# Finer attention steps between expert pieces, single plane loads and earlier x reloads in a fused attention and expert kernel

## What was changed

In the attention work a level becomes two steps (the scaling, then the masked copy), the state recurrence becomes four steps of two links each, and the diagonal is a step of its own; a tile's gate preparation moves to the end of the tile before. The table of distances is new. In the first two expert steps of a visit no attention step is put in, until the sums of the visit before are taken (`hold`). The six plane loads of a later tile, issued together before, are issued one for each attention step, and the order in a unit is f, k, q where it was f, q, k. x is asked for in step 0 or 1 of a visit, or at the end of the visit before where the next pass begins, instead of step 3. The buffer for the weighted sums has three slots instead of two. Ahead of all other TensorE work stand ten products of zeros, 128x128 by 128x512 in float32, and a memset for them is the second instruction of VectorE. The product of the last two weight matrices is spread by a table.

```diff
-    PIECES_AFTER = [{"prepare": 4, "level": 3, "turn_k": 2, "update": 1, "state": 8, "y": 2, "tile": 6}] * 2 + [
-        {"prepare": 9, "level": 8, "turn_k": 6, "update": 6, "state": 12, "y": 8, "tile": 8}] * (NT - 2)
+    PIECES_AFTER = [{"level": 1, "selected": 3, "turn_k": 1, "update": 1, "state": 1, "diag": 2, "y": 2, "tile": 5}] * 2 + [
+        {"level": 3, "selected": 4, "turn_k": 4, "update": 3, "state": 3, "diag": 3, "y": 6, "tile": 6}] * (NT - 2)
+    STATE_PARTS = 4
+    WARM = 10
+    W34_AFTER_PART = {6: 2, 7: 1, 8: 2, 9: 1, 10: 2, 11: 1, 12: 2, 13: 1, 14: 3, 15: 1, 16: 2, 17: 1, 18: 1, 19: 5, 20: 3}
...
-        weighted = sb("weighted", [P, 2, TN])
+        weighted = sb("weighted", [P, KT, TN])
...
+            cut_up = t > 0
+            if t == 0:
+                steps.append(("prepare", t, p0, p1))
+                yield "prepare"
             for li in range(NL):
                 steps.append(("level", t, p0, p1, li))
+                steps.append(("scale", t, p0, p1, li))
+                if cut_up:
+                    yield "level"
+                steps.append(("select", t, p0, p1, li))
...
+                if t == 0 and p0 and li == NL - 1:
+                    steps.append(("prepare", 1, 0, PAIRS))
+                yield "selected"
...
+            for part in range(STATE_PARTS):
+                steps.append(("state", t, p0, p1, part))
+                if cut_up:
+                    yield "state"
+            steps.append(("diag_set", t, p0, p1))
+            if 0 < t < NT - 1:
+                steps.append(("prepare", t + 1, 0, PAIRS))
+            yield "diag"
...
-                        steps.append(("unit_load", t + 2, 0))
-                        steps.append(("unit_load", t + 2, 1))
+                        loads.extend(("plane_load", t + 2, half, plane) for half in range(NHALF) for plane in range(3))
...
+                        if loads:
+                            steps.append(loads.pop(0))
...
+            steps.append(("warm",))
...
-                while to_go <= 0:
+                while to_go <= 0 and not hold:
                     t, did = next(att, (0, "end"))
                     to_go = PIECES_AFTER[t].get(did, 1)
...
+                    hold = u > 0 and ft < LAG
...
                     if (s - LAG) % FT == FT - 1:
                         steps.append(("tile_sums", (s - LAG) // FT))
+                        hold = False
...
+                if ft == (1 if u == 1 else 0) and not split_early(u) and DIRECT <= u + 1 < U_ALL:
+                    reload(u + 1)
+                if ft == FT - 1 and split_early(u + 1) and DIRECT <= u + 2 < U_ALL:
+                    reload(u + 2)
...
-                if ft in (4, 5, 6) and DIRECT <= u + 1 < U_ALL:
-                    steps.append(("x_split", u + 1, ft - 4))
+                split_at = 1 if split_early(u) else SPLITS
+                if split_at <= ft < split_at + KT and DIRECT <= u + 1 < U_ALL:
+                    steps.append(("x_split", u + 1, ft - split_at))
...
-                for plane, loaded in enumerate((f_loaded, q_loaded, k_loaded)):
-                    plane_load(t, h, plane, loaded)
+                for plane in (0, 2, 1):
+                    plane_load(t, h, plane)
...
+            eng.memset(x2[:, 0, :], 0.0).then_inc(warm_set, 1)
...
-                        if i > 2:
-                            w.wait_ge(summed, i - 2)
-                        eng.tensor_tensor(weighted[:, i % 2, :], acc[m][:, :], p_bc[u % 2][:, :], ALU.mult).then_inc(weighted_done, 1)
+                        if i > KT:
+                            w.wait_ge(summed, i - KT)
+                        eng.tensor_tensor(weighted[:, m, :], acc[m][:, :], p_bc[u % 2][:, :], ALU.mult).then_inc(weighted_done, 1)
...
+                if what == "warm":
+                    w.wait_ge(warm_set, 1)
+                    for _ in range(WARM):
+                        eng.matmul(acc[0][:, :], x2[:, 0, 0:P], x2[:, 0, :], start=True, stop=True)
```

More of the change, by code:

```diff
@@ L150, in units_of, with unit_parts @@
             return [(t, 0, NP), (t, NP, PAIRS)] if t == 0 else [(t, 0, PAIRS)]
-        def unit_parts(t, p0, p1, steps):
+        def unit_parts(t, p0, p1, steps, loads):
             halves_here = range(p0 // NP, p1 // NP)
-            steps.append(("prepare", t, p0, p1))
-            yield "prepare"
+            cut_up = t > 0
+            if t == 0:
+                steps.append(("prepare", t, p0, p1))
+                yield "prepare"
             for li in range(NL):
                 steps.append(("level", t, p0, p1, li))
+                steps.append(("scale", t, p0, p1, li))
+                if cut_up:
+                    yield "level"
+                steps.append(("select", t, p0, p1, li))
                 if p0 == 0:
@@ L164, in unit_parts @@
                             steps.append(("diag_load", t, c + 2))
-                yield "level"
+                if t == 0 and p0 and li == NL - 1:
+                    steps.append(("prepare", 1, 0, PAIRS))
+                yield "selected"
             for h in halves_here:
@@ L169, in unit_parts @@
                 steps.append(("update", t, h))
[L170 to L178, removed]
+                if h < halves_here[-1]:
+                    yield "update"
+            if p0 == 0:
+                for c in (2, 3):
+                    steps.append(("diag_sum", t, c))
+                    if t + 1 < NT:
+                        steps.append(("diag_load", t + 1, c - 2))
+            if cut_up:
+                yield "update"
+            for part in range(STATE_PARTS):
+                steps.append(("state", t, p0, p1, part))
+                if cut_up:
+                    yield "state"
[3 more added lines that the diff above has]
+            yield "diag"
             for h in halves_here:
@@ L187, in unit_parts @@
                     if t + 2 < NT:
-                        steps.append(("unit_load", t + 2, 0))
-                        steps.append(("unit_load", t + 2, 1))
+                        loads.extend(("plane_load", t + 2, half, plane) for half in range(NHALF) for plane in range(3))
                 yield "tile" if h == NHALF - 1 else "y"
         def attention(steps):
-            later, part = [], 0
+            later, loads, part = [], [], 0
             for t in range(NT):
@@ L199, in attention @@
                     if waiting and (not live or age >= 3):
-                        live.append(unit_parts(*waiting.pop(0), steps))
+                        live.append(unit_parts(*waiting.pop(0), steps, loads))
                         age = 0
@@ L213, in attention @@
                         elif t < DIRECT and did == "tile":
-                            later.append((part + 1, [("x_split", t, 1), ("x_split", t, 2)]))
+                            later.append((part, [("x_split", t, 1), ("x_split", t, 2)]))
                         yield t, did
@@ L241, in first_part @@
                     steps.append(("probs_load",))
-                if step in (10, 12, 14, 16):
-                    steps.append(("half_split", 0, step // 2 - 5))
+                if step in (11, 13, 14, 16):
+                    steps.append(("half_split", 0, (11, 13, 14, 16).index(step)))
                 if step == 17:
@@ L248, in first_part @@
                 run(att)
-                if step >= 4:
-                    run(weights)
+                for _ in range(W34_AFTER_PART.get(step + 1, 0)):
                     run(weights)
@@ L259, in second_part, with split_early, reload @@
         def second_part(steps, att):
-            to_go = 0
+            to_go, hold = 0, False
+            def split_early(u):
+                return 1 < u < U_ALL - 1 and PASS_OF[u] != PASS_OF[u + 1]
+            def reload(u):
+                g, t = VISITS[u]
+                while g == 0 and ("y_out", t, NHALF - 1) not in steps:
+                    run(att)
+                steps.append(("x_reload", u))
             def piece(what, *index):
@@ L294, in second_part @@
                     steps.append(("x2_store", u - 1))
[L295 to L302, removed]
+                if ft == 3 and u + 1 < E * NT:
+                    steps.append(("p_load", u + 1))
+                while ft == FT - 1 and u + 1 < DIRECT and ("x_split", u + 1, KT - 1) not in steps:
+                    run(att)
+                if ft == (1 if u == 1 else 0) and not split_early(u) and DIRECT <= u + 1 < U_ALL:
+                    reload(u + 1)
+                if ft == FT - 1 and split_early(u + 1) and DIRECT <= u + 2 < U_ALL:
+                    reload(u + 2)
                 if ft == 4 and 0 < g < E:
                     steps.append(("x2_load", u))
-                if ft in (4, 5, 6) and DIRECT <= u + 1 < U_ALL:
-                    steps.append(("x_split", u + 1, ft - 4))
-                while ft == FT - 1 and u + 1 < DIRECT and ("x_split", u + 1, KT - 1) not in steps:
-                    run(att)
+                split_at = 1 if split_early(u) else SPLITS
```

(39 more changed lines are left out.)

## The program it belongs to

```python
# gated linear attention, B=4, H=8, S=768, D=48
f = 1.0 / (1.0 + np.exp(-f_logit))
for t in range(S):
    state = f[:, :, t, :, None] * state + np.einsum('bhd,bhe->bhde', k[:, :, t], v[:, :, t])
    y[:, :, t] = np.einsum('bhd,bhde->bhe', q[:, :, t], state)
x = y in token order, (3072, 384)
# four experts, all of them for every token, D=384, F=1024
p = domain_probs / (domain_probs.sum(-1, keepdims=True) + 1e-09)
for e in range(4):
    out += p[:, e:e + 1] * (np.maximum(x @ w1[e], 0.0) @ w2[e])
# a last gated stage
h = (out @ m2w1) * (out @ m2w2) @ m2w3
result = h @ m2w_out
```

## The kernel as it stood

| | |
|---|---|
| median of 3 executions | 1338.2 us (1333.84 to 1339.74) |
| the profiled execution | 1330.98 us, span 1329.2 us |
| TensorE (PE) busy | 1268.7 us, 95% |
| VectorE (DVE) busy | 532.0 us, 40% |
| ScalarE (ACT) busy | 349.7 us, 26% |
| GpSimd (POOL) busy | 291.1 us, 22% |
| mean granted TensorE clock | 0.988 |

### One profiled run, no edit

How to read it: one execution, slowest core, us unless ns; L and a number is a source line. 1 busy time by engine, 2 the same in 40 slices (tenths; PEclk the granted TensorE clock), 3 DMA queues, 4 the chain that set the end, 5 groups by cost and what they waited for, 6 DMA issues and landing times.

```text
span 1329.2 us, 26229 instructions
## 1 busy us (share of the span) xinstructions
PE 1268.7 (95%) x11824; PEld 1031.5 (78%) x11824; DVE 532.0 (40%) x717; ACT 349.7 (26%) x583; POOL 291.1 (22%) x219
## 2 busy tenths in 40 slices
PE   5978898998999999999999999999999999999999
PEld 4656776777777787888888888888888888888887
DVE  4656666375375485322222222222222322322222
ACT  1233223324314224222311232122212222222221
POOL 2214023035035134001311231133314301001000
PEclk9989999999999999999999999999999999999999
DMA  9855534625525234211422342234323210110100
GB/s 298 222 167 155 154 99 151 180 82 192 159 104 204 74 103 129 81 56 57 173 79 80 103 151 79 80 103 150 127 80 96 71 48 0 48 48 1 48 24 24
DMA packets 60528, 142.18 MB, mean 107 GB/s; under 512 B 6080, under 2 KB 30784, under 8 KB 60416
## 3 DMA queue, kind: packets, MB, share of 16 engines
q1 hardware_dynamic: 60416, 140.50, 33.1%
HBM read 108.97 MB, written 29.93 MB: 105 GB/s over the span
## 4 chain that ended last, share of the span: by engine, by line
PE 85%; DVE 9%; issue 2%; DMA 2%; ACT 1%; SPq 1%; POOL 0%; DVEq 0%; ACTq 0%
PE acc L971 11%; PE hps L971 11%; PE acc L973 11%; PE acc L972 11%; PE hps L973 11%; PE hps L972 11%; PE ring L995 4%; PE acc L1068 3%; PE ring L971 2%; PE ring L973 2%; PE ring L972 2%; DVE faded L856 2%; DVE states L859 2%; DVE x_lo L908 1%; DVE fqk L821 1%
## 5 line engine op out<-in xcount | busy, mean ns | idle before, releaser
L971 PE MATMUL hps<-x_hi,w_half_hi 128*128 128x512 f32 x720 | 286.2, 398 | 16.5 <-DVE h_lo L931 15.3
L931 DVE SCALAR_TENSOR_TENSOR h_lo<-hps,h_hi 128x512 fp32r<-128x512 f32 x192 | 132.2, 691 | 397.2 <-ACT h_hi L794 397.1
L972 PE MATMUL hps<-x_lo,w_half_hi 128*128 128x512 f32 x720 | 282.4, 392 | 0.0
L973 PE MATMUL hps<-x_hi,w_half_lo 128*128 128x512 f32 x720 | 282.4, 392 | 0.0
L794 ACT ACTIVATE h_hi<-hps 128x512 fp32r<-128x512 f32 x192 | 114.9, 599 | 553.3 <-PE hps L973 552.8
L971 PE MATMUL acc<-h_hi,w_half_hi 128*128 128x512 f32 x576 | 229.2, 398 | 7.4 <-DVE weighted L957 5.5
L973 PE MATMUL acc<-h_hi,w_half_lo 128*128 128x512 f32 x576 | 225.4, 391 | 0.8 <-issue 0.8
L972 PE MATMUL acc<-h_lo,w_half_hi 128*128 128x512 f32 x576 | 225.2, 391 | 0.0
L679 POOL TENSOR_TENSOR w_half_lo<-raw,w_half_hi 128x768 fp32r<-128x768 f32 x72 | 133.2, 1855 | 196.3 <-ACT w_half_hi L786 196.2
L971 PEld LDWEIGHTS hps<-x_hi,w_half_hi 128*128 128x128 f32 x720 | 136.1, 189 | 48.6 <-DVE h_lo L931 17.0
L973 PEld LDWEIGHTS hps<-x_hi,w_half_lo 128*128 128x128 f32 x720 | 136.4, 189 | 29.1
(11 more groups left out here) (83 smaller groups left out, 1240.3 us busy)
## 6 DMA issues: line engine op xcount, KB each, us to landing
raw<-w SPq DMA_DIRECT2D x32, 768.0 KB, 6.3
x_dram<-x SPq DMA_DIRECT2D x24, 768.0 KB, 4.1
x_raw<-y_dram SPq DMA_DIRECT2D x22, 768.0 KB, 7.6
fqk<-att_in SPq DMA_DIRECT2D x36, 448.0 KB, 8.0
x<-x_dram SPq DMA_DIRECT2D x18, 768.0 KB, 6.5
p_bc<-probs_dram SPq DMA_DIRECT2D x24, 256.0 KB, 6.2
v_sb<-v_in SPq DMA_DIRECT2D x6, 768.0 KB, 12.6
qn_sb<-qn_in SPq DMA_DIRECT2D x24, 192.0 KB, 3.9
```

The source lines that it names most:

```text
L931: eng.scalar_tensor_tensor(lo[:, :], hps[s % 2][:, :], 0.0, hi[:, :].bitcast(F32), ALU.max, ALU.subtract).then_inc(h_lo_done, 1)
L971: eng.matmul(bank, l_hi, r_hi, start=start, stop=False)
L972: eng.matmul(bank, l_hi, r_lo, start=False, stop=False)
L973: return eng.matmul(bank, l_lo, r_hi, start=False, stop=stop)
```

## Timing with the edit

Run time went down by 1.5%.

| | before | after |
|---|---|---|
| median of 3 executions | 1338.2 us | 1318.32 us (1316.6 to 1318.51) |
| ratio to before, 95% interval | | 0.9853 (0.9818 to 0.9887) |
| profiled execution, span | 1330.98, 1329.2 us | 1318.51, 1316.7 us |
| PE busy, of the span | 1268.7 us, 95% | 1278.0 us, 97% |
| mean granted TensorE clock | 0.988 | 0.984 |

The kernel became 19.9 us faster by the medians. The two profiled executions are 12.5 us apart: the one of before was 7 us under its median, the one of after at the top of its three. The one of before was faster than all 33 others of that kernel on record (the next took 1332.39 us), at a granted clock of 0.988 where the 30 later ones had 0.981 to 0.987. What is read from the traces therefore explains 12.5 us, and a difference of a few microseconds to this one trace can be the accident of one execution.

What follows compares the result with a forecast made beforehand. TensorE was taken to bound the kernel, busy 1268.7 of 1329.2 us. The terms 13 + 3 + 3 + 2 = 21 us led from 1338 to 1317 us; the prediction was 1318 us, range 1303 to 1336 us.

Steps and rivals of the forecast that it cites:

- TensorE bounds the kernel, and only the attention stretch and the start can be won: Whole kernel: TensorE busy 1268.7 of 1329.2 us, hardly stopping behind 550 us; gains possible only in attention and at the start.
- 13 of the 21 us that TensorE waited behind VectorE go: Attention after 200 us: about 13 us goes of waits for h_lo (15.3 us) and the weighted sums (5.5 us).
- 3 us of clock with them: Attention stretch: 3 us of the time lost to a lower granted clock behind the gaps goes with those waits.
- 16 had been forecast: Attention stretch: 13 us of waits behind VectorE and 3 us of clock were to go.
- The third buffer for the weighted sums as one of the reasons: Attention after 200 us: a third buffer helps cut the waits behind VectorE, 5.5 us of them for weighted sums; no separate size.
- 2 us from a faster clock behind the products of zeros: Start, TensorE busy 5.8 of 20 us: zeros fill the wait for data, and a faster clock behind them gives some 2 us.
- 3 us from the next tile's early preparation in the first part: First part of the kernel: preparing the next tile early gains 3 us.
- The rival, 83 pieces for a tile instead of 103: Later tiles' attention: closer work stops TensorE at each link, 2 us for some ten levels, 1350 us; slower by over 0.5%: 0.09.
- 5 forecast: Ahead of the attention stretch: 3 us from early preparation and 2 us from the clock behind the zeros.

## Review

### Why the time was forecast rightly and two of its steps were not

The main cause of the 19.9 us (1338.2 to 1318.32, ratio 0.9853, 0.9818 to 0.9887) is that VectorE's state recurrence of a tile, with the diagonal copy 11.6 us in one block where it was longest in the way, no longer stands ahead of h_lo, the low part of the relu that the next expert products wait for, together with where attention is now placed around the start of a visit. Putting the recurrence back into one block took the kernel to 1332.9 us; dropping only the pause of attention at a visit's start took it to 1332.15 us. Both the cut and the pauses added to the kernel before, with the distances that go with them and nothing else, gave 1315.49 us, 21.0 less than that kernel's runs beside it. The cut alone gave 6.8 us, and with the block whole the pauses gained nothing between the 20th and the 82nd expert relu (that stretch took 2.0 us longer than before; with the cut alone it took 8.4 us less, with both 14.3). Cut and pauses together thus gain as much as the whole change, but the whole change also carries products of zeros that cost it some 7 us: without them it took 1310.72 us. So the parts left (levels in two steps, early x, single plane loads, the new order of the first part) may be worth up to 4.8 us together; they weren't run apart.

**TensorE bounds the kernel, and only the attention stretch and the start can be won: right.** From the 82nd expert relu on both traces run 12.5 us apart to the end.

**13 of the 21 us that TensorE waited behind VectorE go, and 3 us of clock with them: right in mechanism, a little small.** The waits for h_lo (15.3 us) and for the weighted sums (5.5 us) both vanished, 7.0 us of "issue" time appeared where there had been 0.8, and idle time between 200 and 600 us fell by 13.3 us, from 23.9 to 10.6. The clock gave 6.5 us, from 9.5 lost to 3.0, not 3: long gaps had been followed by stretches at a low clock, and the 15 us from 225 to 240 us, with the end of the one of 6.35 us in them, hold 5.2 of the 9.5 us, so such a gap was priced too low. The stretch gained 18.4 us where 16 had been forecast. The Trainium skill, in "TensorE: Matmul & The Clock Gate", Part 1, has the gate pass pulses by how busy the array has been; the trace agrees, with a granted clock of 0.50 behind the gap of 6.35 us.

**The third buffer for the weighted sums as one of the reasons: not shown.** With attention away from a visit's sums, two buffers left no wait for them, and a third changed 1315.49 to 1314.8 us, inside the intervals. What the pause saved was also not mainly that wait: without it no wait for the weighted sums came back, but the "issue" time of TensorE rose from 7.0 to 14.0 us and 7.0 us of clock went with it.

**2 us from a faster clock behind the products of zeros: this step failed, in its sign.** No row stood behind the 2 us; the windows of the kernel before show a clock of 1.00 from 0 to 60 us. The zeros did raise the clock, and the first 64 products of the first level took 1.13 instead of 1.93 us, 0.8 us less. But the zeros run for 11.22 us and the data had come before they ended, so the first level starts at 12.6 us where it starts at 8.6 without them: 4.0 us lost. The gain was over by 17 us, where the granted clock is 0.50 again. Without the zeros the kernel took 1310.72 us, 7.6 us less by the medians and 6.4 by the ratios.

**3 us from the next tile's early preparation in the first part: not shown.** At the first expert relu the changed kernel is 7.5 us ahead (94.06 against 101.63 us), with one level less of tile 1 behind it. At the ninth, with the same attention done, it is 5.3 us behind (162.64 against 157.33), and at the 20th 5.9. Without the zeros it is 12.1, 1.0 and 3.7 us ahead at the three. So what the first part won was mostly lost again in the first expert visit, where tile 1's attention runs; from 100 to 150 us the granted clock is 0.86 there, and 0.99 before. How much of this is the one fast execution that was profiled of the kernel before (1330.98 us, median 1338.2) stays open, as does what early preparation is worth alone.

**The rival, 83 pieces for a tile instead of 103, so that attention stands closer and its chain stops TensorE at each link: it didn't come about.** The pauses more than made up for the distances: attention ends behind 77 expert steps, where it ended behind 73. Without the pauses it ends behind 62, and the kernel took 1332.15 us. So the rival lay near, but by another way than its own: the waits for attention's scores rose only from 2.7 to 4.1 us, the "issue" time by 7.0.

**The sum.** 21 us were forecast and 19.9 measured by the medians, but the profiled executions differ by 12.5 us only. By them the terms are 16 forecast and 18.4 found in the stretch, 5 forecast and 5.9 lost ahead of it. The 7.4 us between the two counts are mostly the kernel before, whose 33 other executions took 1332.39 to 1342.68 us. If the stretch is typical, 1.5 us were gained ahead of it by the medians (an estimate), not 5. Either way the errors partly cancel, a stretch that gained more and a start that gained less: that the total came out so near is partly luck.

**What "issue" was, and what is left open.** In each of the 42 "issue" gaps of 0.6 us or more in the eight traces a 16 KB transfer of TensorE's instruction queue lands 1.2 to 1.7 us before TensorE goes on, and within a trace the gaps lie a multiple of 256 recorded instructions apart, to within one: TensorE waits for its next instructions. Open is what makes these transfers late. Ahead of the longest, 5.4 us in the kernel without pauses, the data queue was at its full share (101.9%), but another gap of 2.45 us came in a window at 24%, and no run changed the transfers alone.

### What to carry to other kernels

Where an in-order engine serves both a long dependent chain and short work that the bounding engine waits for, cut the chain into steps with the short work between them, and look at what the bounding engine waits for next: here the cut alone gave a third of the gain, as its waits moved to the states and the diagonal. Price a gap of TensorE with the clock that follows it: here 9.5 us behind 23.9 us of gaps. Set products of zeros ahead of the real work only where they end before the data comes; here they ended 4.0 us after it, and the kernel was 7.6 us faster without them. Where a profile gives "issue" for a standstill of an engine, look for transfers of its instructions in the gap and count the instructions from one such gap to the next.

### What the runs showed of the hardware

- The clock doesn't stay up through what follows. The first five records of products of zeros took 1061 to 1222 ns, from the seventh on they took 592 ns. They ended at 12.7 us; behind small products with waits of 1.35 us between them the granted clock was 0.50 from 17 us on. Without the zeros the same products were shown at 1.00 but took 1.93 us for 64 at 8.60 and at 18.42 us, where 64 behind the zeros took 1.13 us, and the first eight products of the weights (128x384) took 5.36 us, eight some 9 us later 2.85 us. So the clock column ahead of its first change isn't to be trusted.
- A VectorE operation with two inputs can be held up by GpSimd: faded<-states took 1.87 us while GpSimd's 1.81 us subtraction ran, and ended 0.2 us after it, and took 0.36 us otherwise. The Trainium skill, in "SBUF — State Buffer", "SBUF: two separate sides", calls the port pair that the two share "an exclusive lock, not a bandwidth split"; these rows agree.
- TensorE can stand still for up to 5.4 us, and for 14.0 us in all between 200 and 600 us of one kernel, because its next instructions aren't there. They come in transfers of their own (93 of them, 1.52 MB, 16.3 KB each, in the page's queue list), and 42 gaps in eight traces all stand at the same place in a count of 256 instructions, with such a transfer landing 1.2 to 1.7 us before their end. The Trainium skill, in "Runtime: NRT & Kernel Launch", "Instruction fetch mechanics", tells of 16 KiB blocks whose cost is mostly hidden; the size agrees, and most of the 93 transfers show no gap, but in the attention stretch of these kernels the cost wasn't hidden.
